# Six places of TensorE's order, and a residual's two parts added by VectorE instead of by an identity product

## The edit

The start of TensorE's list gets two more warm-up products and takes expo(0) ahead of scores(0). GpSimd's loop over the recurrence takes its operations in another order. In the attention, zb and pv come before x2 on TensorE (with ScalarE and VectorE to match), ScalarE copies the prT of one late unit before the softmax of the next, and VectorE copies prT and takes the row maximum before the gate norms and the probability scale. The identity product is left out of tok2; `x2_whole` adds x2's two parts on VectorE, and `residual` adds the product to that.

```diff
-WARM_UP = 16
+WARM_UP = 18
...
-        order = [("scores", 0), ("expo", 0), ("expo", 1)]
+        order = [("expo", 0), ("scores", 0), ("expo", 1)]
...
+            if u_ % 2 == 0 and 2 <= u_ <= NU:
+                order += [("zb", u_ // 2 - 1), ("pv", u_ // 2 - 1)]
             if u_ % 2 == 0 and u_ >= 4:
                 order += [("x2", n) for n in x2_after(u_ // 2 - 2)]
-            if u_ % 2 == 0 and 2 <= u_ <= NU:
-                order += [("zb", u_ // 2 - 1), ("pv", u_ // 2 - 1)]
...
# GpSimd, the loop over t
+                    if t == B:
+                        grow_queries(t)
+                        pool.wait_ge(vw_ok, t + 1)
+                        decay_state(t)
                         gate_left(SECOND_CUT[t])
...
+                    elif t in SECOND_CUT:
+                        decay_state(t)
                         pool.wait_ge(xn_ok, t - 2)
...
+                        gate_left(SECOND_CUT[t])
+                        grow_queries(t)
...
# ScalarE, the loop over units
+                if u_ == NU - 2:
+                    prT_evac(u_)
                 if u_ + 1 < NU:
                     softmax_exp(u_ + 1)
...
# VectorE
+            def x2_whole(n):
+
+                for m in range(TM):
+                    after_pe(dve, ("tok1", n // CHUNKS, m))
+                after_read(dve, ("x2", n))
+                nc.vector.tensor_tensor(u[:, n, :], as_f32(x2[0][:, n, :]), as_f32(x2[1][:, n, :]), ALU.add)                    .then_inc(x2_sum_ok, 1)
+
             def residual(n):
 
                 key = ("tok2", n)
+                dve.wait_ge(x2_sum_ok, n + 1)
                 ps = wait_filled(dve, key)
-                nc.vector.tensor_tensor(u[:, n, :], ps[:, 0:D], as_f32(x2[0][:, n, :]), ALU.add).then_inc(free(key), 1)
+                nc.vector.tensor_tensor(u[:, n, :], ps[:, 0:D], u[:, n, :], ALU.add).then_inc(free(key), 1)
...
-                if u_ - 1 in GATES_AT:
-                    gates_norm(GATES_AT.index(u_ - 1))
-                if u_ % 2 == 1 and u_ < NU:
-                    prob_scale(u_ // 2)
                 if u_ < NU:
                     prT_evac(u_)
...
                 if u_ + 2 < NU:
                     softmax_max(u_ + 2)
+                if u_ - 1 in GATES_AT:
+                    gates_norm(GATES_AT.index(u_ - 1))
+                if u_ % 2 == 1 and u_ < NU:
+                    prob_scale(u_ // 2)
...
+            x2_whole(NEARLY)
             for n in range(NEARLY, NT):
                 residual(n)
                 if n > NEARLY:
                     uT_lo(n - 1)
+                if n + 1 < NT:
+                    x2_whole(n + 1)
...
# TensorE, tok2
-                    terms.append((ident_r[:, :], x2[1][:, n, :]))
                     products(ps[:, 0:D], terms).then_inc(full(key), 1)
```

More of the change, by code:

```diff
@@ L73, in mlstm_moe_mixer @@
         ident_b = sb("ident_b", [P, P], BF16)
-        ident_r = sb("ident_r", [P, P], F32R)
         zero_b = sb("zero_b", [P, P], BF16)
@@ L483, in mlstm_moe_mixer @@
         x2_hi_ok = sem("x2_hi_ok")
+        x2_sum_ok = sem("x2_sum_ok")
         h1_hi_ok = sem("h1_hi_ok")
@@ L495, in mlstm_moe_mixer @@
         GSTEPS = 13
-        NCONST = 4
+        NCONST = 3
         NPADS = 2 * RA + RC
@@ L706, in _, with grow_queries, decay_state @@
             pool.wait_ge(mask_ok, 4)
-            nc.gpsimd.tensor_copy(ident_r[:, :], ident[:, :]).then_inc(consts, 1)
+            def grow_queries(t):
+                pool.wait_ge(kq_in[t % RA], 16 * DMAS_TILE * (t // RA + 1))
+                after_pe(pool, ("cell", t - 2))
+                nc.gpsimd.tensor_tensor(qg[t % 2][:, :, :], kq[t % RA][:, 1, :, :], eg[t % 2][:, :, :], ALU.mult)\
+                    .then_inc(qg_ok, 1)
+            def decay_state(t):
+                after_read(pool, ("state", t - B))
+                after_read(pool, ("state", t - 2))
+                nc.gpsimd.tensor_tensor(by_pair(ctmp[t % 2]), by_pair(cst[(t - B) % RC]),
+                                        eg[t % 2][:, :, P - 1:P].to_broadcast([P, PAIRS, HD1]), ALU.mult)\
+                    .then_inc(decayed, 1)
             for t in range(NT):
@@ L716, in _ @@
                         pool.wait_ge(w_in_lo_ok, LO_AT[t - 1] + 1)
-                    if t in SECOND_CUT:
+                    after_read(pool, ("egrow", t))
+                    if t == B:
+                        grow_queries(t)
+                        pool.wait_ge(vw_ok, t + 1)
+                        decay_state(t)
                         gate_left(SECOND_CUT[t])
-                    if t - 1 in SECOND_CUT:
-                        gate_parts(SECOND_CUT[t - 1])
-                    if 3 <= t < NS:
+                    elif t in SECOND_CUT:
+                        decay_state(t)
                         pool.wait_ge(xn_ok, t - 2)
[L723 to L733, removed]
+                        gate_left(SECOND_CUT[t])
+                        grow_queries(t)
+                    else:
+                        if t - 1 in SECOND_CUT:
+                            gate_parts(SECOND_CUT[t - 1])
+                        if t < NS:
+                            pool.wait_ge(xn_ok, t - 2)
+                        grow_queries(t)
+                        if t < NS:
+                            decay_state(t)
             def k_other(key, n, r):
@@ L966, in _ @@
                 if u_ < NU:
-                    prT_evac(u_)
+                    if u_ != NU - 2:
+                        prT_evac(u_)
                     for key in fill[u_]:
@@ L973, in _ @@
                     piece_hi(j)
-                if u_ % 2 == 0 and u_ >= 4:
-                    for n in x2_after(u_ // 2 - 2):
-                        x2_hi(n)
                 if u_ % 2 == 0 and 2 <= u_ <= NU:
@@ L980, in _ @@
                     y_hi(u_ // 2 - 1)
+                if u_ % 2 == 0 and u_ >= 4:
+                    for n in x2_after(u_ // 2 - 2):
+                        x2_hi(n)
                 for key in mix.get(u_, []):
@@ L1370, in _ @@
                     gates_rank(GATES_AT.index(u_))
-                if u_ % 2 == 0 and u_ >= 4:
-                    for n in x2_after(u_ // 2 - 2):
-                        x2_lo(n)
                 if u_ % 2 == 0 and 2 <= u_ <= NU:
@@ L1377, in _ @@
                     y_lo(u_ // 2 - 1)
+                if u_ % 2 == 0 and u_ >= 4:
+                    for n in x2_after(u_ // 2 - 2):
+                        x2_lo(n)
                 for key in mix.get(u_, []):
@@ L1381, in _ @@
                     else:
+                        x2_whole(key[1])
                         residual(key[1])
@@ L1570, in step @@
                     if key[1] == 0:
-                        pe.wait_ge(consts, NCONST - 1)
+                        pe.wait_ge(zero_ok, 1)
+                        for _ in range(WARM_UP):
+                            nc.tensor.matmul(slots["B7"][:, :], zero_b[:, :],
+                                             zero_b[:, :].unsqueeze(1).to_broadcast([P, 4, P]), start=True, stop=True)
+                        pe.wait_ge(consts, NCONST)
                     expo(key[1])
@@ L1575, in step @@
                 elif kind == "scores":
[L1576 to L1580, removed]
                     scores(key[1])
```

## The computation

```
y  = mlstm(q, k, v, gates)            # B=2, H=8, S=768, head 40, recurrent, o-gated
x  = y as (2, 768, 320)
for e in 4 experts:                   # q, k, v 64 wide
    a  = softmax(causal(scale * (x @ wq[e]) @ (x @ wk[e]).T))
    x2 += gate[e] * (a @ (x @ wv[e]) @ wo[e])     # top 2 of 4 gates
h  = relu(x2.T @ w_tok1) @ w_tok2     # token mixer, 768 -> 256 -> 768
u  = x2 + h.T
out = u + relu(u @ w_ch1) @ w_ch2     # channel mixer, 320 -> 1536 -> 320
```

## Baseline

| what | before |
|---|---|
| the profiled execution | 349.51 us, span 347.7 us |
| TensorE (PE) busy | 339.3 us, 98% |
| VectorE / ScalarE / GpSimd busy | 195.6 / 167.1 / 66.1 us |
| granted TensorE clock | full over the whole span |
| PE, 165 to 191 us (end of the attention) | busy 25.45 of 26.00 us |
| PE, 198 to 219 us (last of the token mixer) | busy 20.29 of 21.00 us |
| products x_lo by ident_r | 12, 309 ns each as recorded |
| starts of successive 128x320 products | 0.14 to 0.15 us apart |
| row maximum of one unit, two reduces on VectorE | 1.15 us |

### Its profile

How to read it: one execution, slowest core, us unless ns; L and a number is a source line. 1 busy time by engine, 2 the same in 40 slices (tenths; PEclk the granted TensorE clock), 3 DMA queues, 4 the chain that set the end, 5 groups by cost and what they waited for, 6 DMA issues and landing times.

```text
span 347.7 us, 7554 instructions
## 1 busy us (share of the span) xinstructions
PE 339.3 (98%) x2900; PEld 301.9 (87%) x2900; DVE 195.6 (56%) x450; ACT 167.1 (48%) x380; POOL 66.1 (19%) x93
## 2 busy tenths in 40 slices
PE   8999999999899999999999999999999999999996
PEld 3788888898789889888889998889989899998986
DVE  7799999867986877878864355311214121141213
ACT  8566778566677775765764465412111121111210
POOL 3665444140111120000024444110000000000000
PEclk9999999999999999999999999999999999999999
DMA  6788636100311510220003424000002000020002
GB/s 168 215 264 248 209 108 150 48 0 2 90 48 46 138 47 2 66 73 1 2 2 90 130 60 128 4 2 0 0 2 75 2 0 0 2 75 2 0 0 75
DMA packets 12322, 22.38 MB, mean 64 GB/s; under 512 B 1408, under 2 KB 8672, under 8 KB 12288
## 3 DMA queue, kind: packets, MB, share of 16 engines
q1 hardware_dynamic: 12288, 21.92, 22.3%
HBM read 17.59 MB, written 1.97 MB: 56 GB/s over the span
## 4 chain that ended last, share of the span: by engine, by line
PE 84%; DVE 9%; issue 3%; ACT 3%; DVEq 0%; POOL 0%; ACTq 0%; POOLq 0%
PE psS L1738 18%; PE psB L1434 18%; PE psBcell L1434 14%; PE psS L1434 8%; PE psBcell L1657 3%; PE psBcell L1640 3%; PE psS L1461 3%; PE psB L1657 2%; PE psBcell L1488 2%; PE psB L1640 2%; PE psB L1579 2%; PE psBcell L1479 1%; DVE qs L1195 1%; PE psS L1541 1%; PE psB L1510 1%
## 5 line engine op out<-in xcount | busy, mean ns | idle before, releaser
L1738 PE MATMUL psS<-w_ch_hi,rT_lo 128*128 128x320 f32 x144 | 44.5, 309 | 0.0
L1738 PE MATMUL psS<-w_ch_lo,rT_hi 128*128 128x320 f32 x144 | 44.4, 309 | 0.0
L1738 PE MATMUL psS<-w_ch_hi,rT_hi 128*128 128x320 f32 x144 | 44.3, 308 | 0.0
L1421 DVE SCALAR_TENSOR_TENSOR rT_lo<-psB,rT_hi 128x512 fp32r<-128x512 f32 x18 | 12.5, 692 | 51.3 <-ACT rT_hi L1022 51.3
L1421 DVE SCALAR_TENSOR_TENSOR rT_lo<-psBcell,rT_hi 128x512 fp32r<-128x512 f32 x18 | 12.5, 692 | 45.4 <-ACT rT_hi L1022 45.4
L1022 ACT ACTIVATE rT_hi<-psB 128x512 fp32r<-128x512 f32 x18 | 10.8, 599 | 52.1 <-PE psB L1434 52.1
L919 ACT ACTIVATE pr<-psS,negmax 128x768 f32<-128x768 f32 (+5 forms) x48 | 30.1, 639 | 11.0 <-issue 6.3
L1022 ACT ACTIVATE rT_hi<-psBcell 128x512 fp32r<-128x512 f32 x18 | 10.8, 599 | 49.7 <-PE psBcell L1434 49.7
L647 POOL TENSOR_TENSOR w_ch_lo<-raw,w_ch_hi 128x640 fp32r<-128x640 f32 (+1 forms) x10 | 16.8, 1676 | 72.6 <-ACT w_ch_hi L761 72.4
L1434 PE MATMUL psS<-ks,qs 128*128 128x512 f32 (+3 forms) x128 | 29.2, 353 | 0.4 <-DVE qs L1195 0.4
L1281 DVE TENSOR_REDUCE negmax<-psS 128x1 f32<-128x768 f32 (+5 forms) x48 | 27.6, 616 | 2.5 <-PE psS L1630 2.5
(11 more groups left out here) (325 smaller groups left out, 871.3 us busy)
## 6 DMA issues: line engine op xcount, KB each, us to landing
kq<-in_k_q SPq DMA_DIRECT2D x24, 160.0 KB
ks<-ks SPq DMA_DIRECT2D x6, 384.0 KB, 4.3
vone<-in_v SPq DMA_DIRECT2D x12, 164.0 KB, 5.0
knat<-in_kn SPq DMA_DIRECT2D x12, 160.0 KB, 3.7
sig<-in_og SPq DMA_DIRECT2D x6, 320.0 KB, 5.4
raw<-in_w_ch SPq DMA_DIRECT2D x6, 320.0 KB, 2.9
out_x<-fin SPq DMA_DIRECT2D x12, 160.0 KB, 1.9
raw<-in_w_tok SPq DMA_DIRECT2D x4, 384.0 KB, 3.2
```

The costliest lines, as they stand in the source:

```text
L1421: nc.vector.scalar_tensor_tensor(rT[t % RR][1][:, :], ps[:, :], 0.0, as_f32(rT[t % RR][0][:, :]), ALU.max, ALU.subtract).then_inc(free(key ...
L1738: last = nc.tensor.matmul(ps[:, 512 * (a % 2):512 * (a % 2) + D], lw, rw, start=(mm == 0 and j == 0), stop=(mm == CM - 1 and j == 2))
```

## On the chip

Change in run time: +2.2%.

The changed kernel takes 357.13 us (median of 4 runs, 356.99 to 358.41) against 349.39 us: a ratio of 1.0225, with a 95% interval of 1.0197 to 1.0252. Its profiled execution took 357.22 us, with a span of 355.4 us.

The account below looks back on a forecast made before the run. TensorE was taken to bound the kernel, busy 339.3 of 347.7 us. Gains of 2.8 and losses of 3.3 us summed to 0.5 us slower: 349.8 us, range 347.3 to 351.4.

Parts of the forecast that it names:

- The step on the added sums: Last eight token-mixer sums: additions take about 0.5 us, VectorE needs 1.46 per tile against TensorE's 1.21; last residual 1.6 later.
- The step on the saving: Twelve identity products left out free 1.75 us of TensorE, but only the first four tiles (0.6) run where VectorE has room.
- The step on the probability scale: Attention: scale behind the row maximum loses 0.9 us over three pairs, 0.8 in the pair before the first token-mixer sum.
- The step on the first wait: Attention: TensorE's 1.3 us wait nearly vanishes as VectorE copies prT before the gate norms; with VectorE's queued work, 1.2 back.
- The steps on the other reorderings: Attention and start: two 0.4 us waits end, 0.7 back; reordered start and GpSimd loop give about 0.3.
- the waits of 0.6, 0.4 and 0.4 us: TensorE's attention waits after the longest: both of 0.4 end, 0.7 back; about 1.4 replaces the 0.6.

## Looking back

### Why the prediction was wrong

It forecast 349.8 us, 0.5 us slower, in a range up to 351.4. The kernel took 357.13 us, 7.7 us more than before. The side was right, and the two losses that were named did occur: VectorE's pace in the token mixer and the probability scale behind the row maximum. The second was sized far too small, and one mechanism was left out: here GpSimd's reads held up VectorE operations with two inputs in SBUF, up to 1.83 instead of 0.48 us. The main cause is that the change gave VectorE work that TensorE has to wait for, in stretches where VectorE had no room for it and where GpSimd's reads could hold it up. The added sums alone, with nothing reordered, made the kernel 4.9 us slower (354.25 against 349.37 us). The reorderings without the sums made it 3.9 us slower by the median and 2.7 us by the profile, and all of that comes from one place of the six, the gate norms and the scale behind the row maximum.

Two marks in the profiles place the loss: the start of ScalarE's first uT_hi, behind the attention and the first four token-mixer sums, and of its first rT_hi, the end of the token mixer. By the profiles the moved scale costs 4.7 us and the other reorderings gain 1.9 by the first mark, and the added sums cost 5.0 between the two.

**The step on the added sums failed: "about 0.5" us each.** The forecast was 1.6 us more for the last eight token-mixer sums. The stretch from the first uT_hi to the first rT_hi grew by 5.0 us, from 14.55 to 19.56. Three parts make it up.

- The sums' own length and place: 1.8 us. With GpSimd writing zeros there instead of subtracting, all twelve sums lasted 0.48 us and the stretch took 16.37 us (354.36 us in all). This is the term that was forecast, near the size that was forecast.
- The stretching of sums that began beside a GpSimd subtraction: they lasted 1.83, 0.93 and 0.97 us in the loop, 2.3 us above three times 0.48. The only addition of this width in the rows behind the forecast, 0.48 us, reads PSUM, and GpSimd's subtractions stood in that very stretch of the trace before (rows below). With the same two additions per tile made through PSUM, every one lasted 0.49 us beside the same subtractions and the stretch took 16.70 us (355.36 us in all, with a fall of the clock in the attention that the profile of the changed kernel does not have).
- The clock: 0.9 us. While the first of these sums was held, TensorE did nothing for 2.5 us, and the granted clock then read 0.50, the level of 1.2 GHz. The additions of the next tiles followed one another after 2.02 and 1.96 us, against 1.39 and 1.68 us in the kernel with zeros, whose clock stayed at full: 0.91 us in sum.

GpSimd's timeline of the kernel before, over the last token-mixer sums:

```profile
207.94 1.56 POOL L647 TENSOR_TENSOR w_ch_lo<-raw,w_ch_hi 128x640 fp32r<-128x640 f32 x1 [1.46 <-ACT w_ch_hi L761]
210.65 1.58 POOL L647 TENSOR_TENSOR w_ch_lo<-raw,w_ch_hi 128x640 fp32r<-128x640 f32 x1 [1.14 <-ACT w_ch_hi L761]
```

The last two parts are 2.3 + 0.9 = 3.2 us, what the zeros took away (19.56 - 16.37). Another run bears the split out: with the scale put back, the clock stayed at full behind the same wait of 2.5 us, the first of these intervals was 1.39 us instead of 2.02, and the stretch, 19.16 us, was longer than with the zeros by 2.8 us, just what its four held sums had in excess.

The rule behind the second part stands in the Trainium skill, SBUF — State Buffer, section "SBUF: two separate sides": VectorE and GpSimd share a pair of ports, whichever comes first holds it for its whole instruction and the other is blocked, and a VectorE operation with two SBUF inputs counts only against a GpSimd operation that reads SBUF. The traces agree for VectorE: the held sums end about 0.35 us after the subtraction, a sum that began 0.41 us before one kept its 0.48 us, a memset held none, and additions with an input in PSUM were not held. That GpSimd is blocked in its turn no run here shows.

**The step on the saving failed too: "only the first four tiles (0.6) run where VectorE has room".** In the kernel with the added sums alone the first uT_hi comes at 202.51 us, at 202.50 without them: nothing was saved. Two of the four sums lasted 1.73 and 0.81 us beside GpSimd, and the x2 splits behind them on VectorE held up the token mixer's next products by 0.4 us. It was GpSimd again that took the saving: from the start of the attention's last prT transposes to the first uT_hi it took 18.94 us with the reorderings alone, 18.77 in the changed kernel, and 18.35 with GpSimd writing zeros, which is the 0.6 us forecast.

**The step on the probability scale was right in kind, too small in size.** Forecast were 0.9 us in three pairs and 0.8 in the pair before the first token-mixer sum, against gains of 2.2 elsewhere. With the scale and the gate norms alone put back ahead of the prT copy, the kernel took 352.08 instead of 357.13 us, and the first uT_hi came 4.7 us earlier. Unit by unit, by the starts of the prT transposes in those two kernels, the moved scale costs 0.9, 0.4 and 0.5 us in the three pairs without projections, 1.5 us in the pair before the first token-mixer sum, 0.5 us two pairs before those, and 0.9 us at the start. The wait of zb before the first token-mixer sum was 1.3 us, as forecast (1.4).

**The step on the first wait failed: "1.2 back".** The prT copy did come first and its wait of 1.3 us went away. But VectorE had no free time in that stretch, so TensorE waited 1.9 us a little later, for the PSUM bank that the projection's qs held until VectorE had done the row maximum, the gate norms and the scale. On top of that the two pwide operations of the scale now fell beside a GpSimd subtraction and lasted 1.58 instead of 0.49 us, the same hold as above. VectorE's, GpSimd's and TensorE's rows of the changed kernel:

```profile
93.17 1.58 DVE L1326 TENSOR_TENSOR pwide<-pscale,gate 128x128 f32<-128x128 f32 x2
92.83 1.56 POOL L647 TENSOR_TENSOR w_out_lo<-raw,w_out_hi 128x640 fp32r<-128x640 f32 x1 [15.41 <-ACT w_out_hi L777]
96.04 0.41 PE L1698 MATMUL psB<-ident,pwide 128*128 128x128 f32 x2 [1.92 <-DVE qs L1214]
```

Instead of 1.2 us gained, 0.9 were lost. That the hold is 1.1 us of the wait of 1.9 is read from these rows; no run took it away.

**The steps on the other reorderings were right.** With the scale first and without the sums the kernel takes 347.45 us, 0.5% or 1.8 us less than before, and the waits of 0.6, 0.4 and 0.4 us are gone. The forecast had about 1.6 us there (0.7 for two waits, 0.6 for the third, 0.3 for the start). By the starts of the prT transposes, 0.6 us came where the two waits were and 0.6 where the third was. The start gave more than forecast: in the six reordered kernels the first transposes began 0.6 to 1.1 us earlier than before.

### What to carry to other kernels

Before work goes from a full engine to one with idle time, look at the stretch where it will run, not at the average: VectorE was 56% busy over the span, but its free time in the last token-mixer sums was 0.40 us per tile, less than one addition. Put next to it what GpSimd does in that stretch; a VectorE operation with both inputs in SBUF can last as long as the GpSimd operation that it meets and a little more, and one with an input in PSUM did not (1.83 us against 0.49 us here, beside a subtraction of 1.5 us). And when a wait is removed by moving an operation back, ask who waits for the operation that was moved: here the moved scale removed a wait of 1.3 us at one place and lost 4.7 us net over six of the twelve pairs.

### What was not expected of the hardware

A 320-wide VectorE addition took 0.48 us alone and up to 1.83 us beside a GpSimd subtraction of 1.54 us. Idle stretches of TensorE of nearly the same length did not always lower its clock. After 2.5 us without work the granted clock fell to 0.50 in the changed kernel and in the one with the sums alone; in the kernel with the scale first the same wait of 2.5 us left it at 1.00. After a wait of 1.9 us in the attention it fell in one profile, that of the kernel with the sum in PSUM, and not in three others with the same wait. The work from the third to the fifth unit's prT transposes, around that wait, took 12.15 us where the clock fell and 10.56 in the changed kernel, where it did not. Runs of one kernel differed in this as well: with GpSimd writing zeros, two took 353.3 and 353.9 us at a mean granted clock of 1.000 and 0.999, and two 354.8 us at 0.994 and 0.995. So differences of about a microsecond between such kernels are to be read with the granted clock beside them. The Trainium skill, Perfetto Trace Analysis, section "Matmul Optimizations", says that "the matmul engine dynamically scales power based on utilization, so it's important that matmuls execute back-to-back in batches"; the rows agree so far that the clock fell only behind waits of TensorE, and why it fell in one of two like cases stays open.
